# Attention and two expert layers on one core: the third group's w1 is split earlier, a row step and two x2 steps are moved

### Which function is being tuned?

```python
def _moe2_ref(x, w_gate, w1, w2):
    N, D = x.shape              # 3072, 384
    E = w_gate.shape[1]         # 8
    logits = x @ w_gate
    logits = logits - logits.max()
    P = np.exp(logits)
    for _ in range(8):
        P /= P.sum(1, keepdims=True) + 1e-09     # a row step
        P /= P.sum(0, keepdims=True) + 1e-09     # a column step
        P *= N / E
    out = np.zeros((N, D), dtype=np.float32)
    for e in range(E):
        h = np.maximum(x @ w1[e], 0.0)           # w1[e]: 384 x 1024
        ye = h @ w2[e]                           # w2[e]: 1024 x 384
        out += P[:, e:e + 1] * ye
    return out
```

### Which lines change?

In group 1 VectorE makes group 2's w1 sums within the first product (ahead of the sum "11_0") in place of k = 2 of the second; ScalarE writes the three high parts after `h_hi` of "21_0", and GpSimd subtracts parts 0 and 1 ahead of `h_lo` of "22_1" and part 2 behind `h_lo` of "12_1". The row step 5, of which the first three operations stood ahead of k = 0, is now whole at k = 2, behind two accumulations. In the first group of the last expert of a pass, `xt_sums` steps 4 and 5 move from the first product to k = 5 and k = 6 of the second.

```diff
@@ GpSimd, group
+                one = isinstance(g, int) and g == 1
                 for name in LOW:
+                    if one and name == "22_1":
+                        w1_lo(g + 1, 1 - j, range(2))
                     h_lo(g, name)
...
                     if in_sink(g):
-                        w1_lo(g + 1, 1 - j)
+                        w1_lo(g + 1, 1 - j, range(2, 3) if one else range(3))
                     w2_lo(g + 1, 1 - j)
@@ ScalarE, group
                 h_hi(g, "21_0")
+                if one:
+                    for part in range(3):
+                        w1_hi(ex + j, g + 1, 1 - j, part)
                 relu(g, "22_1")
...
                 elif nxt or j == 0:
-                    for part in range(3):
-                        w1_hi(ex + j, g + 1, 1 - j, part)
+                    if not one:
+                        for part in range(3):
+                            w1_hi(ex + j, g + 1, 1 - j, part)
                     w2_hi(ex + j, g + 1, 1 - j)
@@ VectorE, group
                 if second:
                     sink_columns(3)
+
+                    w1_sums(ex + j, g + 1, 1 - j)
                 sums(g, 0, ("11",))
...
                 sums(g, 1, ("u4",))
-                next_x2(4)
+                if j:
+                    next_x2(4)
...
                 sums(g, 1, ("u3", "22"))
-                next_x2(5)
...
-                if second:
-                    sink_rows(5, (0,))
                 for k in range(PB):
                     if second and k == 2:
-                        sink_rows(5, (1,))
-                    if k == (2 if second else 0) and (nxt or j == 0):
+                        sink_rows(5)
+                    if not second and k == 0 and (nxt or j == 0):
                         w1_sums(ex + j, g + 1, 1 - j)
+                    if j == 0 and k in (5, 6):
+                        next_x2(k - 1)
```

More of the change, by code:

```diff
@@ L593, in w2_lo, with w1_lo @@
                                        ALU.subtract).then_inc(w2_low, 1)
-            def w1_lo(g, j):
+            def w1_lo(g, j, parts=range(3)):
                 raw_ = quad(j)
                 h, l, to = w1s[j]
-                for part, (w, r_) in enumerate(((slice(W_11, W_22), raw_[:, :, :, 0]),
-                                                (slice(W_22, S_1), raw_[:, 1:3, :, 1]),
-                                                (slice(S_1, NW), to[:, S_1:NW]))):
+                for part in parts:
+                    w, r_ = ((slice(W_11, W_22), raw_[:, :, :, 0]), (slice(W_22, S_1), raw_[:, 1:3, :, 1]),
+                             (slice(S_1, NW), to[:, S_1:NW]))[part]
                     pool.wait_ge(w1_high, g * 3 + part + 1)
@@ L865, in group @@
                 g = ex * QUADS + j
-                zero = isinstance(g, int) and g == 0
+                zero, one = (isinstance(g, int) and g == i for i in range(2))
                 keep_p1(g, 0)
@@ L1368, in chained, with sink_rows @@
                 dve.wait_ge(sink, sk_n[0])
-            def sink_rows(r, parts=(0, 1)):
+            def sink_rows(r):
                 if r == 0:
                     dve.wait_ge(exp_done, 1)
[L1373 to L1380, removed]
+                chained(dve.tensor_reduce(tot[:], prob[:], AX.X, ALU.add))
+                chained(dve.tensor_scalar(tot[:], tot[:], EPS_SUM, None, ALU.add))
+                chained(dve.reciprocal(tot[:], tot[:]))
+                chained(dve.tensor_tensor(prob[:], prob[:], tot[:].unsqueeze(2).to_broadcast([128, CH * B, E]),
+                                          ALU.mult))
+                chained(dve.tensor_reduce(cold[:], prob[:].rearrange("p n e -> p e n"), AX.X, ALU.add))
             def sink_columns(r):
```

### Where does the old version spend its time?

The page is one execution under the profiler, slowest core; times in us unless marked ns, Lnnn a source line. Parts: engine busy times, 40 slices in busy tenths (PEclk is TensorE's granted clock), DMA queues, the critical chain, the costliest instruction groups (busy, mean ns, idle before and its releaser), DMA issues. The chain is left out here.

```text
span 2290.6 us, 37984 instructions
## 1 busy us (share of the span) xinstructions
PE 2227.5 (97%) x13699; PEld 2078.7 (91%) x13699; DVE 1735.1 (76%) x3049; ACT 1007.2 (44%) x1702; POOL 468.8 (20%) x310
## 2 busy tenths in 40 slices
PE   3899999999999999999999999999999999999999
PEld 3799999999999889999998999999998999999998
DVE  7898888888855877776778777776778777777775
ACT  3566666566555433443334333344334433344332
POOL 0000000000000432332223223332223322233222
PEclk9999999999999999999999999999999999999999
DMA  3311111111103031111111231011110211111111
GB/s 110 95 52 52 52 50 50 50 50 50 43 29 136 31 111 48 37 55 55 55 45 38 83 111 56 28 55 55 55 55 28 83 56 56 47 36 56 55 55 28
DMA packets 70725, 131.33 MB, mean 57 GB/s; under 512 B 5512, under 2 KB 36488, under 8 KB 70536
## 3 DMA queue, kind: packets, MB, share of 16 engines
q1 hardware_dynamic: 70536, 129.14, 17.5%
HBM read 114.96 MB, written 14.16 MB: 56 GB/s over the span
## 5 line engine op out<-in xcount | busy, mean ns | idle before, releaser
L606 POOL TENSOR_TENSOR h_l<-u_s,h_h 128x512 fp32r<-128x512 f32 x192 | 246.6, 1306 | 1609.8 <-ACT h_h L854 1609.8
L1745 PE MATMUL bank<-w_h,h_h 128*128 128x384 f32 x1536 | 516.6, 336 | 5.0 <-POOL h_l L606 3.8
L1746 PE MATMUL bank<-w_l,h_h 128*128 128x384 f32 x1536 | 515.3, 335 | 0.0
L1747 PE MATMUL bank<-w_h,h_l 128*128 128x384 f32 x1536 | 515.2, 335 | 0.0
L1563 PE MATMUL bank<-x_l,w_h 128*128 128x512 f32 x1056 | 414.2, 392 | 0.0
L1562 PE MATMUL bank<-x_h,w_h 128*128 128x512 f32 x1056 | 414.0, 392 | 0.0
L1564 PE MATMUL bank<-x_h,w_l 128*128 128x512 f32 x1056 | 413.2, 391 | 0.0
L1360 DVE SCALAR_TENSOR_TENSOR acc<-bank,prob,acc 128x384 f32<-128x384 f32 x352 | 214.7, 613 | 183.7 <-PE bank L1747 181.0
L1745 PEld LDWEIGHTS bank<-w_h,h_h 128*128 128x128 f32 x1536 | 289.9, 189 | 8.9 <-POOL h_l L606 5.4
L1746 PEld LDWEIGHTS bank<-w_l,h_h 128*128 128x128 f32 x1536 | 289.8, 189 | 2.0
L1747 PEld LDWEIGHTS bank<-w_h,h_l 128*128 128x128 f32 x1536 | 289.8, 189 | 0.0
(11 more groups left out here) (188 smaller groups left out, 3972.8 us busy)
## 6 DMA issues: line engine op xcount, KB each, us to landing
stage<-w_ SPq DMA_DIRECT2D x48, 768.0 KB, 6.5
w_raw<-w_ SPq DMA_DIRECT2D x96, 384.0 KB, 3.6
qb<-q_in_ SPq DMA_DIRECT2D x24, 192.0 KB
kb<-k_in_ SPq DMA_DIRECT2D x24, 192.0 KB
vb<-v_in_ SPq DMA_DIRECT2D x24, 192.0 KB
x_hi<-x2h_s SPq DMA_DIRECT2D x36, 128.0 KB, 1.8
x_lo<-x2l_s SPq DMA_DIRECT2D x36, 128.0 KB, 1.8
x_h<-x_hi SPq DMA_DIRECT2D x3, 1536.0 KB, 10.0
```

What stands on the lines that cost most here:

```text
L606: pool.tensor_tensor(tiles_of(h_l, name), group_sum(name), tiles_of(h_h, name).bitcast(F32), ALU.subtract).then_inc(hl_done, 1)
L1745: pe.matmul(dst, h_h[:, f, t_], w2h[:, fw], start=n == 0, stop=False)
L1746: pe.matmul(dst, h_h[:, f, t_], w2l[:, fw], start=False, stop=False)
L1747: mm = pe.matmul(dst, h_l[:, f, t_], w2h[:, fw], start=False, stop=n == 3)
```

### How fast was the old version?

| what | us |
|---|---|
| median of 3 runs (lowest, highest) | 2292.6 (2290.17, 2294.21) |
| the profiled execution: its time, its span | 2292.41, 2290.6 |
| TensorE busy, matmuls | 2227.5 (97% of the span), granted clock 0.993 |
| VectorE, ScalarE, GpSimd busy | 1735.1, 1007.2, 468.8 |
| TensorE's waits from 830 us on, all for GpSimd's h_l (L606) | 3.8 in 4 waits, longest 1.5 |
| all TensorE waits on `sum_of_columns` (L1678) | 3.8 in 3 waits, longest 3.1 |
| group 1: the four w1 sums of group 2 on VectorE (L1260 to L1265) | 798.82 to 800.38 |
| group 1: w1 low parts 0 and 1 on GpSimd (L602) | 794.68 to 797.75 |
| group 1: w1 low part 2, then the two of w2 on GpSimd | 801.55 to 807.61 |

### What happened to the run time?

Change in run time: -0.23%.

The changed kernel took 2287.2 us (median of 19 runs, 2286.03 to 2288.67) against 2293.64 us for the kernel before, timed again beside it. The ratio is 0.9977 with a 95% interval of 0.997 to 0.9984: 0.23% faster, 3.7 to 6.9 us. The kernel before is spread widely: of 32 runs 8 lie between 2289.21 and 2290.23 us and 22 between 2293.03 and 2294.81 us, with mean granted clocks of 0.994 to 0.996 and of 0.992 to 0.993. The span of the profiled execution fell from 2290.6 to 2284.5 us.

A forecast was written before the change was run, and what follows sets the result against it. The prediction took TensorE, busy 97% of the span, to bound the expert layer. It summed 2.4 us at the pass ends and 1.2 us in group 1 to 3.6 us, giving 2289.0 us, range 2284.8 to 2292.8.

The forecast's parts named there:

- The wait: Ends of passes 0 and 1: x2 step 4 leaves VectorE's chain ahead of sum "22_1"; TensorE waits 1.2 us less at each.
- 1.2 us each, 2.4 us in all: Both pass ends: the gain from moving x2 step 4, with step 5 counted as nothing.
- no more than 8 us can be won: Ceiling on the gain: TensorE's waits in group 1 (1.15 and 3.07 us) and at the pass ends (3.8 us).
- 4.2 us of old waits against 3.0 us of new costs: Group 1: old TensorE waits removed, less losses from late h_l and row step 5, leaving a gain of 1.2 us.
- The two old waits: Group 1: the 1.15 us wait for the first accumulation goes, and most of the 3.07 us column sum wait.
- It waits 1 us: Group 1: VectorE waits 1 us for the w1 load, issued at 777.0 and landing 6.7 us later.
- TensorE loses about 2 us: Group 1: sums "22_1" and "12_1" come about 2 us late, and GpSimd's h_l had been just in time.
- costs about 1 us: Group 1: row step 5, now under GpSimd's w2 work, costs about 1 us more.
- The slower side: Group 1: late load and stretched w1 sums delay "22_1" 4 us, column sum waits 3 us; about 2297.5 us, slower 0.07.

### Why was the prediction right on the direction and the range, and too small in size?

The prediction was 2289.0 us, 3.6 us faster, within 2284.8 to 2292.8 us; 2287.2 us was measured, 6.4 us below the median of the kernel before (3.7 to 6.9 us by the ratio's interval). It started from 2292.6 us, a median of three runs, and the median of 19, these three among them, is 1.0 us higher. It held a change within 0.2% to be the likeliest, at 0.63, and one of over 0.2%, at 0.3, came about, with 0.23% by the ratio.

**The main cause is the two pass ends.** Where the x2 steps 4 and 5 left the first product of the last expert of a pass, the two pass ends became 2.59 and 2.73 us shorter, 5.3 of the 6.1 us by which the profiled span shrank. With only the x2 steps moved, the kernel took 2288.18 us against 2293.57, and the pass ends shrank by 2.58 and 2.73 us.

**The wait: right.** The prediction took 1.2 us per pass end, from step 4 alone, since step 5 stands behind the sum on which GpSimd's h_l hangs. The first wait went from 1.53 to 0.34 us (1.19 us) and at the second end from 1.37 to 0.19 us (1.18 us), while the second wait of each end stayed at 0.44 to 0.45 us. With one operation of step 4 put back, the waits were 0.94 and 0.77 us and each end 0.6 us longer. Step 5 was not moved by itself in any run.

**The clock: the term that was missing.** "1.2 us each, 2.4 us in all" should have been 2.6 to 2.7 us each. The step that failed is that a wait was priced by its own length, with nothing for the clock behind it. In the trace of the kernel before, TensorE's granted clock stood at 1.00 until the waits of 1.53 and 0.45 us; behind them it was 0.57 on average for 4 us (two levels, 2.4 and 1.2 GHz), and matmuls started 0.32 us apart in place of 0.17. After the change it stays at 1.00. The price comes from a kernel in which only the group 1 changes were made: it had the old waits (1.54 and 0.45 us) at the first pass end, the clock happened not to fall, and this stretch was 1.39 us shorter than in the kernel before. 1.19 + 1.39 = 2.58 us, which is what the first pass end gave (2.59 us). The second gave 2.73 us: 1.18 of wait, and 1.55 us that fits a fall but was not isolated. In the traces a fall followed the long waits at three of four pass ends, and none of the eight with waits of 0.94 us or less; that is a count, not a rule. The same term is left out where the prediction says that no more than 8 us can be won, which is the sum of the waits, and in the statement, made with the profile before, that a time is saved only where a wait of TensorE goes away. The Trainium skill, page "TensorE: Matmul & The Clock Gate", section "What's actually happening", says that a monitor sets this clock between 1.2 and 2.4 GHz by how busy the array has lately been; the rows agree on the levels and on the direction.

**Group 1: near the forecast in size, and that by luck.** The prediction set 4.2 us of old waits against 3.0 us of new costs and got 1.2 us. Two kernels, both with the x2 steps moved, differ by the group 1 changes alone: 2288.18 us without them and 2287.20 us with them, about 1.0 us by the medians. Against the widely spread kernel before, the group 1 changes alone gave 2291.72 us, ratio 0.9998 (0.9988 to 1.0007), no gain shown. In the pair of traces before and after, groups 0 to 2 became 0.48 us shorter. The steps do not add up as forecast:

- The two old waits, 1.15 and 3.07 us, went, as said.
- "It waits 1 us" for the load: 1.60 us, since the load landed after 7.1 us and not 6.7; and the first of the sums took 1.11 us in place of 0.42.
- "TensorE loses about 2 us" for GpSimd's h_l: 1.52 + 0.57 us, and 0.34 us ahead of them.
- Row step 5 "costs about 1 us": 1.70 us.

New waits of 4.13 us thus stand against 4.22 us of old ones, and two later column sums each held TensorE up by some 0.3 us more (an estimate from the starts of its matmuls, 0.46 us apart there in place of 0.17). What gave the 0.48 us is the clock again: in the kernel before it fell behind the 3.07 us wait too, ten matmuls started 0.32 us apart in place of 0.17, some 1.5 us by that estimate, and in the changed kernel's trace it did not fall. So the costs were set too small and the clock was left out, and in this pair of traces the two errors nearly cancelled.

The clock is not always spared there. In the kernel with half of step 4 put back, and in the one with the group 1 changes alone, it fell behind the new waits (0.57 and 0.62 from 798 to 802 us). The wait for the column sum then was 0.17 and 0.78 us in place of 1.70, and groups 0 to 2 took 75.09 and 75.64 us against 75.08 without a fall. There the slower matmuls fill up a wait for VectorE's chain of P, and so such a fall costs between nothing and 0.6 us.

**What made the costs in group 1 so large.** I took it first for the late load. With that load issued 30 us earlier the kernel took 2287.30 us, no different, and TensorE's wait stayed at 1.51 us: the w1 sums now met GpSimd's h_l and two of them took 1.42 and 1.51 us in place of 0.42. The Trainium skill, page "SBUF — State Buffer", section "SBUF: two separate sides", says that a VectorE operation with two SBUF inputs and a GpSimd operation that reads SBUF exclude each other for a whole instruction; the trace agrees, with GpSimd busy from 783.16 to 785.89 us and the second stretched sum ending at 786.16 us. The prediction named this stretching only as its way to a slower kernel. The three edits of group 1 (the w1 sums, GpSimd's order, the row step) were not run one by one.

**The slower side** (22_1 pushed back by 4 us, 2297.5 us) did not come. The sum "11_0" was 3.35 us late, 3.7 us measured from group 0. VectorE had some slack behind it, so GpSimd's h_l of "22_1" began 3.1 us later by that measure (794.57 us, against 791.78 in the kernel before), where about 2 us had been forecast, and TensorE waited only 2.4 us more on that account. The 2297.5 us do not follow from the working either: 7 us lost against 6 gained gives 1 us, and for the 4 us of further slips no row was named.

**What stays open:** how often a fall follows a wait in runs without a profile of this kind, and so how much of the spread of the kernel before (2289.21 to 2294.81 us) is falls. Its faster runs have the higher mean clock, and the kernels without the long waits at the pass ends spread over only 1.4 to 2.6 us; both fit, but neither was taken apart. Against the quarter of its runs near 2290 us the changed kernel gains some 2.6 us, and not 6.4.

### What carries over to other kernels?

When TensorE is busy nearly all the time (97% here) and only a few waits are left, look at the granted clock in the microseconds behind each wait. There the last 1.2 us of a wait cost 2.6 us, and taking two small operations of another engine out of the way gave both parts back. Price work moved onto VectorE by what GpSimd does at that time: sums of 0.42 us took up to 1.51 us beside it, and in row step 5 an operation of 0.18 us with a single tensor as its input took 1.39 us while GpSimd was busy. Before moving work ahead, look at when its data lands and at what else runs there, since removing one of two overlapping delays gave nothing here. In a stretch whose pace another engine partly sets, as VectorE's chain of P does in group 1, waits removed from TensorE come back elsewhere: 4.22 us went and 4.13 us came.

### What did the runs show of the hardware that was not expected?

- Two waits of 1.53 and 0.45 us, 0.8 us apart, were followed by a stretch of about 3 us at 1.2 GHz in the kernel before, and with 1.54 and 0.45 us by none in another kernel: equal waits, both outcomes, 1.39 us apart.
- A fall just ahead of a place where TensorE waits for VectorE cost little: in kernels with the same code there, groups 0 to 2 took 75.09 and 75.64 us with it and 75.08 us without it, and the waits of 1.5 and 0.57 us ahead of it were alike in all three.
- In the kernel with only the x2 steps moved, the fall behind the wait of 3.06 us held until 814 us (0.50 from 808 to 812 us, 0.61 in the kernel before), and groups 0 to 2 took 1.10 us more than in the kernel before with the same code there. No wait stood behind this fall to take it up.
